# Attention as straight-line code, with v's window copied on GpSimd, zero rows written in two halves, and q/k transposes moved next to those of the probabilities

## The chip, the cores and the metric

One Trainium2 chip, of which the kernel uses one core. The time is the device time of one execution in microseconds, from 3 executions of the kernel before. The profile shows one further execution. Engines are called as the profile calls them: PE is TensorE (PEld its weight loads), DVE VectorE, ACT ScalarE, POOL GpSimd, SP SyncE. SPq rows are DMA issues of SP.

## The reference

q, k and v are 2 x 8 x 768 x 64 (batches, heads, positions, width of a head), fp32. Attention sees the first 8 positions and the last 96; its output goes through a soft mixture of 8 experts and then through a top-2 mixture of 8 experts.

```python
scores = scale * np.matmul(q, k.transpose(0, 1, 3, 2))
keep = is_global | is_local          # the first n_global keys, or one of the last n_local
scores = np.where(keep, scores - slopes * dist, -1000000000.0)
a = np.exp(scores - scores.max(-1)) ; a = a / (a.sum(-1) + 1e-09)
attn = np.matmul(a, v)
x = attn.transpose(0, 2, 1, 3).reshape(B * S, H * D)
x = moe_ref(x, phi, w1, w2)          # soft dispatch: 32 slots, 8 experts 512 -> 1024 -> 512
out = moe2_ref(x, w_gate, w_noise, noise, w1, w2)   # each token to 2 of 8 experts
```

## The kernel before, in words

The kernel has three stages, one behind the other: attention (to about 124 us), the soft layer (to about 195 us) and the top-2 layer. Only attention is edited; the others are touched through the loads of their weights.

**Attention.** A *pair* is two heads of one batch; there are 4 per batch (PAIRS), 8 in all (NPAIR). A pair has QB = 6 query blocks of 128 positions, and each block is one *unit*; UPB = 24 units make a batch. A block i reads 256 keys: its own 128 and 128 others, which are block 0 for i = 1, and for i of 2 and up the first 32 keys of all (GLOB) and the last 96 of block i-1. These "windows" of 256 are laid out by copying: kT by POOL (`window`, L561), v by loading it twice from memory. `load_v` (L432) issues six DMAs per pair, three for each head: v_own (all six blocks), and into v_win the global rows (broadcast to four blocks) and the rows 32 to 127 of blocks 1 to 4.

A unit u goes through the engines so: PE multiplies q and k (`scores`, L1338); DVE adds the bias and takes the row maximum (L1005, in the profile CUSTOM_DVE_ANT_0); ACT takes the exponential and the row sum (L744); DVE adds a small constant to the sum (L1013) and takes the reciprocal (L1027); POOL multiplies the probabilities by it (L586); PE transposes them (`transpose_probs`, L1343, shown as line L1268); DVE copies the transposed ones out of PSUM (L1021); PE multiplies by v (`heads`, L1367 and L1370); ACT stores the result. The engines are staggered by hand: in the step for unit u, PE does

```python
scores(u)
transpose_probs(u - 3)
heads(u - 4)
prepare()        # only for i = 1, 2, 3: four of the twelve transposes of q and k for the next pair
```

and DVE does L1005 of u, L1013 of u-1, L1021 of u-3, L1027 of u-1, and for the first three pairs in two units each the bias of a later head (L907). POOL does L586 of each unit, and behind those of i = 1 and 2 its copies for kT's window (L568 and L569 with a small mark L536 before them; L572).

All four engines run these steps in a hardware loop over the batches (`Fori(0, B)`), 24 units per trip and 3 to 5 more steps in which the pipeline runs empty; waits compare with a register's value that depends on the trip. Semaphores carry the order.

**SP's queue.** SP issues all loads of this stage, in program order. After q and k of pairs 0 and 1 and v of pairs 0 and 1 it goes through p = -1 to 5: q and k of pair p+3 (once those of pair p+1 are transposed), v of pair p+2 (once pair p's heads are done, L470), one 2 MiB unit of expert weights (not for p = 3), and for p = 0 to 3 a quarter of the rows of `out` set to zero (L478), since the last layer adds into them. p = -1 loads small tables too. Behind these, from L489 on, come the other weight units, each once the data in its place is used up: two with the start of the last pair, one when x is transposed (L500), one when the soft layer's first product is done (L503), and the rest one by one.

## Time and profile before

| | |
|---|---|
| runs | 436.75, 436.78, 439.05 us; median 436.78 |
| the profiled execution, its own time | 437.14 us |
| its span | 435.3 us |
| mean granted clock of PE | 0.946 of 2.4 GHz |
| busy | PE 391.3, PEld 289.8, DVE 208.3, ACT 177.9, POOL 203.9 us |
| DMA | 91.48 MB, 210 GB/s over the span |

The span is the time from the first to the last instruction; the execution has 1.8 us more around it. Start times are us from the span's start. "Idle before" in brackets is the time that the engine stood before an instruction, and behind the arrow what ended it. "issue" is idle time that the profile gives to nobody. PE's busy time is modelled and covers some waiting inside the engine, so the distance between starts tells more than the busy time.

### The profile page before, as it was taken

What the parts mean: (1) busy time and instruction counts of PE and PEld (TensorE: products, weight loads), DVE (VectorE), ACT (ScalarE), POOL (GpSimd) and SP (SyncE); (2) the same over time, 40 slices, a digit from 0 to 9 for tenths busy, and PEclk for the clock granted to TensorE, in tenths of its full rate; (3) what the DMA queues carried; (4) which work ended last, traced back from release to release, by engine and by line L of the source; (5) the groups of instructions that cost most, each with busy time, mean ns of one, the idle gap of its engine ahead of it and who ended that gap; (6) DMA issues with size and microseconds to landing.
All of it is one profiled execution on the core that took longest, in us unless ns stands there. A gap on an engine that the chain in (4) does not pass through costs nothing.

```text
span 435.3 us, 9624 instructions
## 1 busy us (share of the span) xinstructions
PE 391.3 (90%) x3107; PEld 289.8 (67%) x3107; DVE 208.3 (48%) x712; ACT 177.9 (41%) x439; POOL 203.9 (47%) x398
## 2 busy tenths in 40 slices
PE   6899798699997988788699999999999999999980
PEld 6566455466664665644498787887887877878860
DVE  3689665567954020059635263632723625445210
ACT  2667466467622110036135262632723525445220
POOL 4565544345541020000524656567555665748673
PEclk9699989879999999869789999999999999999995
DMA  8879999997886999999264868775784752414333
GB/s 164 198 207 251 253 293 247 277 208 237 272 337 184 397 396 397 395 399 378 88 222 126 233 217 227 238 203 112 219 225 133 227 145 27 56 27 54 45 42 48
DMA packets 81990, 91.48 MB, mean 210 GB/s; under 512 B 51585, under 2 KB 51585, under 8 KB 81953
## 3 DMA queue, kind: packets, MB, share of 16 engines
q1 hardware_dynamic: 76368, 81.94, 57.8%
q0 software_dynamic: 5296, 9.05, 14.7%
q8 instruction: 22, 0.36, 0.3%
q14 instruction: 16, 0.12, 0.1%
q10 hardware_dynamic: 288, 0.00, 0.0%
HBM read 79.84 MB, written 11.14 MB: 209 GB/s over the span
## 4 chain that ended last, share of the span: by engine, by line
PE 45%; issue 21%; POOL 16%; DMA 11%; DVE 4%; ACT 2%; POOLq 1%; DVEq 0%; ACTq 0%
PE y_bank L1601 19%; POOL arena L586 10%; DMA weight_ring<-in_moe_w 10%; PE y_bank L1604 9%; PE bank L1592 5%; PE bank L1524 3%; PE bank L1268 2%; PE bank L1460 2%; POOL turn_mark L536 2%; PE bank L1539 1%; POOL out_rows L682 1%; ACT w_hi L697 1%; DMA counts_i<-in_n_local 1%; POOL arena L572 1%; DVE row_hot L1190 1%
## 5 line engine op out<-in xcount | busy, mean ns | idle before, releaser
L1601 PE MATMUL y_bank<-w_hi,hT_hi 128*128 128x512 f32 x224 | 91.9, 410 | 0.0
L1213 DVE SCALAR_TENSOR_TENSOR hT_lo<-bank,hT_hi 128x512 fp32r<-128x512 f32 x56 | 38.7, 691 | 107.3 <-ACT hT_hi L843 106.7
L1601 PE MATMUL y_bank<-w_lo,hT_hi 128*128 128x512 f32 x224 | 87.9, 392 | 0.0
L843 ACT ACTIVATE hT_hi<-bank 128x512 fp32r<-128x512 f32 x56 | 33.5, 598 | 106.1 <-PE y_bank L1604 103.2
L586 POOL TENSOR_TENSOR arena<-arena,row_inv 128x512 f32<-128x512 f32 (+1 forms) x48 | 49.4, 1032 | 51.2 <-DVE row_inv L1027 51.2
L536 POOL TENSOR_TENSOR turn_mark<-turn_mark 128x1 f32<-128x1 f32 x148 | 44.7, 306 | 59.3 <-ACT arena L861 29.5
L1604 PE MATMUL y_bank<-w_hi,hT_lo 128*128 128x512 f32 x224 | 60.4, 391 | 0.0
L744 ACT ACTIVATE arena<-arena,neg_max 128x256 f32<-128x256 f32 (+1 forms) x96 | 46.3, 482 | 26.3 <-DVE neg_max L1005 25.4
L682 POOL DMA_INDIRECT out_rows<-arena,add_row x28 | 44.6, 1591 | 14.2 <-issue 14.2
L1604 PEld LDWEIGHTS y_bank<-w_hi,hT_lo 128*128 128x128 f32 x224 | 42.1, 188 | 9.7
L1601 PEld LDWEIGHTS y_bank<-w_hi,hT_hi 128*128 128x128 f32 x224 | 43.0, 192 | 7.3
L1005 DVE CUSTOM_DVE_ANT_0 arena<-bank,arena 128x256 f32<-128x256 f32 (+1 forms) x96 | 34.5, 396 | 27.5 <-issue 27.2
L1601 PEld LDWEIGHTS y_bank<-w_lo,hT_hi 128*128 128x128 f32 x224 | 42.2, 189 | 7.4
L697 ACT ACTIVATE arena<-bank 128x512 f32<-128x512 f32 (+2 forms) x52 | 24.7, 498 | 34.9 <-PE bank L1268 21.9
L1338 PE MATMUL bank<-arena 64*128 64x256 f32 (+1 forms) x192 | 36.0, 445 | 1.9 <-DVE neg_max L1005 1.1
L646 POOL DMA_INDIRECT c_fetched<-c_rows,fetch_row x29 | 31.8, 1095 | 12.5 <-issue 12.3
L1592 PEld LDWEIGHTS bank<-c4T,g_stack 128*128 128x128 f32 x224 | 33.2, 195 | 6.3 <-issue 3.1
L1110 DVE TENSOR_TENSOR w_lo<-weight_ring,w_hi 128x512 fp32r<-128x512 f32 x56 | 36.1, 706 | 0.7
L1268 PE MATMUL bank<-ident,arena 128*128 128x128 f32 x157 | 26.9, 301 | 10.1 <-DMA arena<-in_k 7.7
L697 ACT ACTIVATE w_hi<-weight_ring 128x512 fp32r<-128x512 f32 x64 | 34.8, 622 | 0.0
L1268 PE MATMUL y_bank<-ident,arena 128*128 128x128 f32 x190 | 33.2, 296 | 1.2 <-POOL arena L586 1.1
L1592 PE MATMUL bank<-c4T,g_stack 128*128 128x128 f32 x224 | 32.6, 270 | 0.5 <-DVE c4T L1222 0.5
(200 smaller groups left out, 547.0 us busy)
## 6 DMA issues: line engine op xcount, KB each, us to landing
weight_ring<-in_moe_w SPq DMA_DIRECT2D x17, 2048.0 KB, 14.5
weight_ring<-in_moe_w SPq DMA_DIRECT2D x22, 1024.0 KB, 5.4
arena<-in_moe_w SPq DMA_DIRECT2D x4, 2048.0 KB, 9.5
arena<-in_q SPq DMA_DIRECT2D x16, 192.0 KB, 4.8
arena<-in_k SPq DMA_DIRECT2D x16, 192.0 KB, 5.0
arena<-in_v SPq DMA_DIRECT2D x16, 192.0 KB, 2.9
out_rows<-zero_row SPq DMA_DIRECT2D x4, 768.0 KB, 10.6
arena<-in_v SPq DMA_DIRECT2D x16, 96.0 KB, 3.1
```

Source lines behind the costliest of these rows:

```text
L536: g.tensor_tensor(turn_mark[:, turns[0]:turns[0] + 1], turn_mark[:, 0:1], turn_mark[:, 0:1], ALU.add)
L586: g.tensor_tensor(prob[u % 4][:, :, off:], prob[u % 4][:, :, off:], row_inv[:, u % 4, :].unsqueeze(2).to_broadcast([P, 2, WIN - off]), ALU ...
L682: pool.indirect_dma_start(out=out, out_offset=bass.IndirectOffsetOnAxis(ap=add_row[k][:, 0:1], axis=0), in_=y_sb[:, k], in_offset=None, bo ...
L697: return nc.scalar.activation(o, i, ACT.Copy)
L744: last = nc.scalar.activation(own, own, ACT.Exp, bias=neg_max[:, u % 2, h:h + 1], scale=-1.0, accum_out=row_sum[:, u % 4, h:h + 1])
L1110: vec.tensor_tensor(w_lo[e % 2][:, c, :], weights((1, 2, e))[:, c, :], w_hi[e % 2][:, c, :], ALU.subtract).then_inc(w_lo_stored, 1)
L1213: vec.scalar_tensor_tensor(hT_lo[:, own, :].rearrange("p f t -> p (f t)"), bank[half][:], 0.0, hT_hi[:, own, :].rearrange("p f t -> p (f t ...
L1268: return nc.tensor.transpose(o, i, ident[:])
L1338: last = mm(score_bank(u, h)[:, off:WIN], qT[s][own, i * P:(i + 1) * P], kT[s][own, i, off:], start=True, stop=True)
L1592: last = mm(bank[half][:, f * P:(f + 1) * P], g_stack[:, e, col:col + P], c4T[:], start=True, stop=True)
L1601: mm(y_of(i), hT_hi[:, n, :], w[e % 2][:, n, :], start=(n == 0 and w is w_hi), stop=False)
L1604: last = mm(y_of(i), hT_lo[:, n, :], w_hi[e % 2][:, n, :], start=False, stop=(n == FC - 1))
```

## The change

1. `load_v` is one DMA per pair, into v_own laid out by head; v_win is no longer loaded. A new `v_window` on POOL copies blocks 1 to 4 of v_own to v_win (behind L586 of i = 2), and then block 0's first 32 rows over rows 0 to 31 of the four (behind that of i = 3). PE waits for both before the heads product of block 2.
2. Zero rows are written in two halves, for p = 3 and p = 5, instead of four quarters for p = 0 to 3.
3. There is no loop over batches: the steps run from unit 0 to 47 (and 3 to 5 more) in one go, and waits compare with constants. The mark L536 of `window` drops out, since it is issued only when the value is a register's.
4. On PE, the q/k transposes stand between `transpose_probs` and `heads`, not behind `heads`.

```diff
@@ -376,6 +375,7 @@
         def bias_cols(i):
             return (0, P) if i == 0 else (P, WIN) if i == 1 else (P + WIN, WIN)
 
+        ZERO_AFTER = (PAIRS - 1, NPAIR - 3)
...
 
             def load_v(p):
                 b, hp = divmod(p, PAIRS)
-                for h in range(2):
-                    sp.dma_start(v_own[p % 2][:, :, h * HD:(h + 1) * HD],
-                                 v[b, 2 * hp + h].rearrange("(i p) d -> p i d", p=P)).then_inc(v_loaded[p % 2], 16)
-
-                    sp.dma_start(v_win[p % 2][0:GLOB, :, h * HD:(h + 1) * HD],
-                                 v[b, 2 * hp + h, 0:GLOB].unsqueeze(1).to_broadcast([GLOB, QB - 2, HD])
-                                 ).then_inc(v_loaded[p % 2], 16)
-                    sp.dma_start(v_win[p % 2][GLOB:P, :, h * HD:(h + 1) * HD],
-                                 v[b, 2 * hp + h].rearrange("(i p) d -> p i d", p=P)[GLOB:P, 1:QB - 1, :]
-                                 ).then_inc(v_loaded[p % 2], 16)
+                sp.dma_start(v_own[p % 2].rearrange("p h i d -> p (h i) d"),
+                             v[b, 2 * hp:2 * hp + 2].rearrange("h (i p) d -> p (h i) d", p=P)).then_inc(v_loaded[p % 2], 16)
...
                     load_v(p + 2)
                 if p in UNIT_AFTER:
                     load_unit(UNIT_AFTER.index(p))
-                if 0 <= p < ZERO_PARTS:
+                if p in ZERO_AFTER:
 
                     sp.wait_ge(zeros_made, 1)
-                    first, end = [TT * part // ZERO_PARTS for part in (p, p + 1)]
+                    part = ZERO_AFTER.index(p)
+                    first, end = [TT * n // len(ZERO_AFTER) for n in (part, part + 1)]
                     sp.dma_start(out.rearrange("(n p) d -> p n d", p=P)[:, first:end, :],
                                  zero_row[:].unsqueeze(1).to_broadcast([P, end - first, DM])).then_inc(rows_zeroed, 16)
                 if p < 0:
...
+            def v_window(p, part):
+
+                own, win = v_own[p % 2], v_win[p % 2]
+                if part == 0:
+                    pool.wait_ge(v_loaded[p % 2], V_DMAS * (p // 2 + 1))
+                    if p >= 2:
+
+                        pool.wait_ge(heads_ready, QB * (p - 1))
+                    g.tensor_copy(win, own[:, :, 1:QB - 1, :]).then_inc(v_win_ready, 1)
+                else:
+
+                    pool.wait_ge(v_win_ready, 2 * p + 1)
+                    g.tensor_copy(win[0:GLOB], own[0:GLOB, :, 0:1, :].to_broadcast([GLOB, 2, QB - 2, HD])).then_inc(v_win_ready, 1)
...
-                with g.Fori(0, B) as b:
-                    for u in range(UPB):
-                        pp, i = divmod(u, QB)
-                        off = P if i == 0 else 0
-                        pool.wait_ge(inv_ready, UPB * b + (u + 1))
-                        g.tensor_tensor(prob[u % 4][:, :, off:], prob[u % 4][:, :, off:],
-                                        row_inv[:, u % 4, :].unsqueeze(2).to_broadcast([P, 2, WIN - off]), ALU.mult).then_inc(probs_ready, 1)
-                        if 1 <= i <= 2:
-
-                            stored = 3 * PAIRS * b + (3 * (pp + 1) + 2)
-                            if pp + 1 < PAIRS:
-                                window((pp + 1) % 2, i - 1, stored)
-                            else:
-                                with g.If(b < B - 1):
-                                    window(0, i - 1, stored)
+                for u in range(UPB * B):
+                    p, i = divmod(u, QB)
+                    off = P if i == 0 else 0
+                    pool.wait_ge(inv_ready, u + 1)
+                    g.tensor_tensor(prob[u % 4][:, :, off:], prob[u % 4][:, :, off:],
+                                    row_inv[:, u % 4, :].unsqueeze(2).to_broadcast([P, 2, WIN - off]), ALU.mult).then_inc(probs_ready, 1)
+                    if 2 <= i <= 3:
+                        v_window(p, i - 2)
+                    if 1 <= i <= 2 and p + 1 < NPAIR:
+                        window((p + 1) % 2, i - 1, 3 * (p + 1) + 2)
...
-                    for u in range(UPB + 4):
-                        if u < UPB:
-                            scores(u)
-                        if 3 <= u < UPB + 3:
-                            transpose_probs(u - 3)
-                        if u >= 4:
-                            heads(u - 4)
...
+                for u in range(UPB * B + 4):
+                    if u < UPB * B:
+                        scores(u)
+                    if 3 <= u < UPB * B + 3:
+                        transpose_probs(u - 3)
+                    p, i = divmod(u, QB)
+                    if 1 <= i <= 3 and p + 1 < NPAIR:
+                        n = 3 * (p + 1) + i - 1
+                        if i == 1:
+                            pe.wait_ge(qk_loaded[(p + 1) % 2], QK_DMAS * ((p + 1) // 2 + 1))
+
+                        pe.wait_ge(qk_stored, n)
+                        transpose_qk((p + 1) % 2, i - 1, n)
+                    if u >= 4:
+                        heads(u - 4)
```

What this makes of the instructions, in three places. Line numbers of the new code differ by a few from those of the old.

SP, from q and k of pair 4 to those of pair 5 (p = 1 and the start of p = 2), before:

```order
L429 DMA arena<-in_q 128x6x64 x2
L429 DMA arena<-in_k 128x6x64 x2
L435 DMA arena<-in_v 128x6x64
L438 DMA arena<-in_v 32x4x64
L441 DMA arena<-in_v 96x4x64
L435 DMA arena<-in_v 128x6x64
L438 DMA arena<-in_v 32x4x64
L441 DMA arena<-in_v 96x4x64
L454 DMA weight_ring<-in_moe_w 128x8x512
L478 DMA out_rows<-zero_row 128x3x512
L429 DMA arena<-in_q 128x6x64 x2
L429 DMA arena<-in_k 128x6x64 x2
```

and now:

```order
L429 DMA arena<-in_q 128x6x64 x2
L429 DMA arena<-in_k 128x6x64 x2
L434 DMA arena<-in_v 128x12x64
L446 DMA weight_ring<-in_moe_w 128x8x512
L429 DMA arena<-in_q 128x6x64 x2
L429 DMA arena<-in_k 128x6x64 x2
```

Six v loads (`arena<-in_v`) became one, and the write of zero rows (`out_rows<-zero_row`) in front of the next q and k is gone.

PE, one unit with i = 1: scores (L1338; L1332 now), the transposes of the probabilities (into y_bank), those of q and k (into bank), heads (L1367, L1370; L1363, L1366). Before:

```order
L1338 MATMUL bank<-arena 128x256
L1336 REGISTER_ALU
L1338 MATMUL bank<-arena 128x256
L1343 REGISTER_ALU
L1268 MATMUL y_bank<-ident,arena 128x128 x4
L1367 MATMUL bank<-arena 64x128 x2
L1370 MATMUL bank<-arena 64x128 x2
L1387 REGISTER_ALU
L1268 MATMUL bank<-ident,arena 128x128 x4
L1332 REGISTER_ALU
L1336 REGISTER_ALU
L1338 MATMUL bank<-arena 128x256
```

and now:

```order
L1332 MATMUL bank<-arena 128x256 x2
L1263 MATMUL y_bank<-ident,arena 128x128 x4
L1263 MATMUL bank<-ident,arena 128x128 x4
L1363 MATMUL bank<-arena 64x128 x2
L1366 MATMUL bank<-arena 64x128 x2
L1332 MATMUL bank<-arena 128x256 x2
```

The q/k transposes moved in front of the heads product, directly behind the other transposes; the register arithmetic is gone.

POOL, L586 (L592 now) of i = 1, 2 and 3 and the copies between them, before:

```order
L586 TENSOR_TENSOR arena<-arena,row_inv 128x512
L565 REGISTER_ALU
L536 TENSOR_TENSOR turn_mark<-turn_mark 128x1
L568 COPY arena<-arena 128x128
L569 COPY arena<-arena 128x4x32
L585 REGISTER_ALU
L586 TENSOR_TENSOR arena<-arena,row_inv 128x512
L572 COPY arena<-arena 128x4x96
L585 REGISTER_ALU
L586 TENSOR_TENSOR arena<-arena,row_inv 128x512
```

and now:

```order
L592 TENSOR_TENSOR arena<-arena,row_inv 128x512
L561 COPY arena<-arena 128x128
L562 COPY arena<-arena 128x4x32
L592 TENSOR_TENSOR arena<-arena,row_inv 128x512
L575 COPY arena<-arena 128x512
L565 COPY arena<-arena 128x4x96
L592 TENSOR_TENSOR arena<-arena,row_inv 128x512
L579 COPY arena<-arena 32x512
```

The mark is gone; L575 stands behind the second L592 and in front of kT's copy L565 (L572 before), L579 behind the third.

## Rows read from the trace of the kernel before

**Rows 1.** The page, GB/s of all DMA in 40 slices of 10.9 us.
```profile
GB/s 164 198 207 251 253 293 247 277 208 237 272 337 184 397 396 397 395 399 378 88 222 126 233 217 227 238 203 112 219 225 133 227 145 27 56 27 54 45 42 48
```

**Rows 2.** The chain of waits, 50 to 92 us: start, length, what.
```profile
65.59 5.86 issue
```

**Rows 3.** Timeline of POOL, 9 to 125 us: start, length, line, operation, idle before.
```profile
41.24 1.54 POOL L586 TENSOR_TENSOR arena<-arena,row_inv 128x512 f32<-128x512 f32 x1 [1.10 <-DVE row_inv L1027]
...
51.74 0.61 POOL L586 TENSOR_TENSOR arena<-arena,row_inv 128x256 f32<-128x256 f32 x1 [0.77 <-DVE row_inv L1027]
...
62.61 1.04 POOL L586 TENSOR_TENSOR arena<-arena,row_inv 128x512 f32<-128x512 f32 x1 [0.96 <-DVE row_inv L1027]
64.42 2.04 POOL L586 TENSOR_TENSOR arena<-arena,row_inv 128x512 f32<-128x512 f32 x2 [0.77 <-DVE row_inv L1027]
...
78.75 1.04 POOL L586 TENSOR_TENSOR arena<-arena,row_inv 128x512 f32<-128x512 f32 x1 [0.77 <-DVE row_inv L1027]
...
82.37 0.61 POOL L586 TENSOR_TENSOR arena<-arena,row_inv 128x256 f32<-128x256 f32 x1 [0.77 <-DVE row_inv L1027]
...
95.62 1.04 POOL L586 TENSOR_TENSOR arena<-arena,row_inv 128x512 f32<-128x512 f32 x1 [0.95 <-DVE row_inv L1027]
...
101.04 0.61 POOL L586 TENSOR_TENSOR arena<-arena,row_inv 128x256 f32<-128x256 f32 x1 [0.77 <-DVE row_inv L1027]
...
104.14 0.29 POOL L568 COPY arena<-arena 128x128 f32<-128x128 f32 x1
...
106.14 0.50 POOL L572 COPY arena<-arena 128x384 f32<-128x384 f32 x1
107.58 1.04 POOL L586 TENSOR_TENSOR arena<-arena,row_inv 128x512 f32<-128x512 f32 x1 [0.94 <-DVE row_inv L1027]
109.39 1.04 POOL L586 TENSOR_TENSOR arena<-arena,row_inv 128x512 f32<-128x512 f32 x1 [0.77 <-DVE row_inv L1027]
...
113.00 0.61 POOL L586 TENSOR_TENSOR arena<-arena,row_inv 128x256 f32<-128x256 f32 x1 [0.77 <-DVE row_inv L1027]
```

**Rows 4.** Who waited for whom, PE, 12 to 125 us: total, times, longest.
```profile
PE bank L1268 <- DMA arena<-in_k: 6.8, 2, 3.8
```

**Rows 5.** Timeline of SP: its DMA issues from 38 to 56 us.
```profile
38.87 3.90 SPq L429 DMA_DIRECT2D arena<-in_q  x2
42.82 5.97 SPq L429 DMA_DIRECT2D arena<-in_k  x2
...
53.94 0.48 SPq L454 DMA_DIRECT2D weight_ring<-in_moe_w  x1
...
55.09 2.36 SPq L429 DMA_DIRECT2D arena<-in_q  x2
```

**Rows 6.** Busy time by stretch; last three: granted clock, DMA share, GB/s.
```profile
34.00:36.00 2.00, 1.94 (x22) 1.32 (x22) 2.00 (x13) 1.09 (x4) 1.23 (x2) 1.00 1.29 239
86.00:88.00 2.00, 2.00 (x9) 1.07 (x8) 0.44 (x4) 0.98 (x2) 0.00 (x0) 0.50 1.09 300
128.00:130.00 2.00, 1.99 (x18) 1.69 (x17) 1.97 (x6) 0.72 (x2) 0.00 (x0) 1.00 0.40 160
```

**Rows 7.** Timeline of PE: clean pair, and the start of the next stage.
```profile
101.29 0.66 PE L1268 MATMUL y_bank<-ident,arena 128*128 128x128 f32 x4
...
101.88 0.44 PE L1367 MATMUL bank<-arena 128*64 128x128 f32 x4
...
123.90 1.09 PE L1268 MATMUL bank<-ident,arena 128*128 128x128 f32 x8
```

**Rows 8.** Timeline of DVE in the clean pair.
```profile
105.99 0.42 DVE L1005 CUSTOM_DVE_ANT_0 arena<-bank,arena 128x256 f32<-128x256 f32 x1 [0.92 <-issue]
...
106.68 0.16 DVE L1013 TENSOR_SCALAR row_sum<-row_sum 128x2 f32<-128x2 f32 x1
...
109.67 0.79 DVE L1013 TENSOR_SCALAR row_sum<-row_sum 128x2 f32<-128x2 f32 x1
```

**Rows 9.** The chain of waits behind attention.
```profile
149.37 21.92 DMA weight_ring<-in_moe_w
```

More of the change, by code:

```diff
@@ L53, in attention_two_moe_layers @@
     FIRST = 3
-    ZERO_PARTS = 4
     ZEROED = 2 * 16
@@ new lines, in scores @@
+                def scores(u):
+                    p, i = divmod(u, QB)
+                    s, off = p % 2, P if i == 0 else 0
+                    if i == 0:
+                        pe.wait_ge(qk_stored, 3 * (p + 1))
+                    if i in (1, 2):
+                        pe.wait_ge(window_ready, 2 * p + i)
+                    for h in range(2):
+                        if 2 * u + h >= 3:
+                            pe.wait_ge(logits_ready, 2 * u + h - 2)
+                        own = slice(h * HD, (h + 1) * HD)
+                        last = mm(score_bank(u, h)[:, off:WIN], qT[s][own, i * P:(i + 1) * P],
+                                  kT[s][own, i, off:], start=True, stop=True)
+                    last.then_inc(scores_ready, 1)
@@ new lines, in heads @@
+                def heads(u):
+                    p, i = divmod(u, QB)
+                    s, hv = p % 2, u // HALF
+                    if i == 0:
+                        pe.wait_ge(v_loaded[s], V_DMAS * (p // 2 + 1))
+                    if i == 2:
+                        pe.wait_ge(v_win_ready, 2 * (p + 1))
+                    if i % HALF == 0:
+                        pe.wait_ge(out_bank_free, hv + 1)
+                    pe.wait_ge(probT_stored, u + 1)
+                    own = [slice(h * HD, (h + 1) * HD) for h in range(2)]
+                    o = bank[6 + hv % 2][:, i % HALF * P:(i % HALF + 1) * P]
+                    if i > 0:
+                        for h in range(2):
+                            mm(o[own[h], :], v_own[s][:, h, 0, :] if i == 1 else v_win[s][:, h, i - 2, :],
+                               probT[u % 2][:, h, 0, :], start=True, stop=False)
+                    for h in range(2):
+                        last = mm(o[own[h], :], v_own[s][:, h, i, :], probT[u % 2][:, h, 1, :], start=(i == 0), stop=True)
+                    last.then_inc(heads_ready, 1)
```

191 lines of the change are left out of this document (70 added, 121 removed).

## The prediction, made before the kernel was run

> **What bounds the kernel now.** I read the page first. Its slices show the kernel's two ways of using DMA: 160 to 340 GB/s in the first twelve, which are attention, and just under 400 from the fourteenth to the nineteenth, where weights stream [rows 1]. Which engine sets attention's pace the chain of waits tells: it goes through POOL's normalisation L586 and through issue time, and holds pieces with nothing but issue in them, this one of 5.86 us [rows 2]. So I used L586, six per pair of heads and 48 in all, as the clock of the attention stage. I write M(p,i) for the one of pair p, query block i.
>
> In the POOL timeline the reader is to look at starts only [rows 3]. An undisturbed pair, the seventh (p = 6), takes 113.00 - 101.04 = 11.96 us. Three places are longer:
> - M(3,0) to M(3,3): 62.61 - 51.74 = 10.87, against 107.58 - 101.04 = 6.54 in the clean pair. Loss **4.33 us**.
> - M(5,0) to M(5,3): 95.62 - 82.37 = 13.25 against 6.54. Loss **6.71 us**.
> - M(3,4) to M(4,4), which holds the end of the loop's first trip: 78.75 - 64.42 = 14.33 against 11.96. Loss **2.37 us**.
>
> The first two have one cause. PE waits twice for the DMA of k, 6.8 us together [rows 4], and just after the second wait the granted clock is 0.50 for a while, the lower level of 1.2 GHz [rows 6], so part of the loss is a slow PE. Why k is late stands in SP's timeline [rows 5]: the q loads of two successive pairs are issued at 38.87 and 55.09, 16.2 us apart, while PE needs a pair each 12. Between them SP stands in the k issues for 5.97 us, since weights and zero rows lie in front of them, and then issues six v loads until the weight unit at 53.94, 5.1 us.
>
> How much DMA time a cycle needs: short packets (256 bytes, q, k and v) run at 239 GB/s [rows 6] and weights at 398 GB/s [rows 1]. Before, a cycle is 0.79 MB of q and k plus 0.66 MB of v (6.1 us), 2.10 MB of weights (5.3) and 0.79 MB of zeros (2.0): 13.4 us, over the 12 of a pair, and the rest of the 16.2 is DMA that waits for SP's issues.
>
> **The change, part by part.**
>
> *v loads.* Twelve issues for two pairs become two. Per pair 0.66 MB becomes 0.39 MB, 1.1 us less DMA time; SP gives up 5.1 us of issuing for a single issue. *Zero rows.* They leave the cycles of pairs 0 to 2. The first half (1.57 MB, 4.0 us) goes behind pair 3's v, where no weight unit is loaded; the second behind v of the last pair and the sixth unit, where no q or k is left to load. The cycles now need: 5.0 + 5.3 = 10.3 us; with the first half 5.0 + 4.0 = 9.0; the last 1.7 + 5.3 + 4.0 = 11.0. All are under 12. Each q/k load can start about 1 us after M(p,0) and is wanted first at M(p+1,4), 11.96 + 8.35 = 20.3 us behind M(p,0); behind 1.7 + 5.3 it needs about 11. I take both k waits as gone: **-11.04 us**. SP also comes 6 us earlier through its opening list, which nothing on the path waits for; that is costed at nothing, and with its cover gone it would still only help. What is late next in these places is the POOL-DVE cycle below.
>
> *No loop over batches.* PE, DVE, ACT and POOL no longer drain after 24 units. The whole boundary goes: **-2.37 us**. The register arithmetic ahead of waits also goes. The profile does not count it as busy, and an engine can do it while it would wait anyway, so I cost it at nothing; the waits are the cover. The mark L536 on POOL goes too; it lies in a unit that PE paces, so nothing again.
>
> *Order on PE.* In three units of each of seven pairs, four q/k transposes now follow those of the probabilities. A group of four lasts 0.66 and the next group starts 0.59 after it (101.29 to 101.88), so two groups cost 1.18; eight in a row last 1.09, so 1.02 less the same overlap of 0.07 [rows 7]. Those units are paced by PE: DVE stands 0.92 us before L1005 at 105.99, which reads what PE has just computed [rows 8]. I take (1.18 - 1.02) x 21 = **-3.4 us**. From below the bound is nothing. From above, a pair in which PE never held anything up would be five units of 1.04 + 0.77 and one of 0.61 + 0.77, 10.43 us, 1.53 under 11.96 and for seven pairs 10.7; I am near the lower row, since it is the one that measures transposes. The heads product, now 0.6 later, feeds only a store and frees a buffer two units on.
>
> *Copies on POOL.* Each pair gains a copy of 128x512 (L575 of the new code) and one of 32x512 (L579). POOL has one-input copies in rows: 128x128 in 0.29, 128x384 in 0.50 [rows 3], so 512 columns are an estimated 0.61, and I take the 32-partition one as dear. They stand in gaps that POOL has between two M, 0.94 us before M(6,3) and 0.77 in other units. But the gap is not free. A steady unit is M's 1.04 plus 0.77 = 1.81 us, and the 0.77 is DVE: L1013, the PSUM copy L1021 and the reciprocal. L1013, a 128x2 operation, takes 0.16 beside an idle POOL and 0.79 at 109.67, where it ends at 110.46, POOL's M at 110.43 [rows 8]. So it is held while POOL works. In the clean pair L572 follows M(6,2) at 106.14, so this M ends there; two PE units earlier by 0.16 make it 105.82, and the new copy ends at 106.43. L1013 is ready at 106.68 less the 0.48 that three such units gave: 106.20. It is held for 0.23, and with the start-up of a copy I say 0.28 us per pair, **+2.2 us** for eight. Behind M(p,3) I take that L1013, waiting since M began, gets in at M's end, and the copy is hidden beside L1021: nothing. Bounds: nothing at all, since all lies in idle time, to 1.22 us per pair = 9.8, if both copies stand in the cycle in full. PE's product of block 2 now waits for the second copy, ready about 0.6 after M(p,3), when PE reaches it.
>
> The Trainium skill, SBUF — State Buffer, section "SBUF: two separate sides", says that the pair of ports shared by DVE and GpSimd is an exclusive lock held for a whole instruction. The 0.79 us row agrees. By that rule alone, if POOL's next instruction took the lock first each time, the sum would carry +9.8 where I put +2.2; that is the first rival.
>
> *Behind attention.* PE's transposes of x begin at 123.90 [rows 7]. From there PE, DVE and ACT run a chain to 149.37, which then waits 21.92 us for a weight [rows 9]. The loads concerned start only when x is transposed or a part of the soft layer is done; before them DMA idles (busy for 0.40 of a stretch [rows 6]). So that stream starts with the end of attention, and so does the whole rest. I pass the gain on in full.
>
> Sum: -11.04 - 2.37 - 3.4 + 2.2 = **-14.6 us**. The profiled execution took 437.14 (span 435.3); less 14.6 it is 422.5. The median of the runs is 0.36 below that execution, so I forecast **422.2 us**.
>
> **Rivals.**
> 1. *POOL is in the cycle in full.* +9.8 instead of +2.2: 429.8 us. For it: the held L1013, and that window copies L568, L569 and L572 stand on the same engine. Against: L1013 waits for one instruction only in every row, and a waiting request should be served between two. Chance 0.12.
> 2. *A k wait remains.* Late loads are cured only if SP gets past the weights in time; if the larger one stays, 422.2 + 6.7 = 428.9. Against: the 12 - 10.3 us spare per cycle. Chance 0.07.
> 3. *The change shortens attention and not the kernel.* If the weight stream behind it were bound by all bytes since the start, it would end when it does now: 436.8 us. Against: the idle DMA ahead of it. Chance 0.04.
> 4. *Slower.* The copies have 64-column runs and one reads a broadcast row in 32 partitions; if POOL needs for each what its slowest 512-column instruction took, 1.54 us at 41.24 [rows 3], both in the cycle, that is 3.08 x 8 = 24.6 on 437.14 - 16.8 = 420.3: 444.9, or 444.6 by the median. It decides from 16.8 / 8 = 2.1 us per pair. Chance 0.04, since copies in rows are at a third of that.
>
> **How the numbers follow.** The forecast has 0.73. Its own range is 418.5 (POOL free, and PE gaining 1.5 more of the 7.3 that its bound leaves) to 426 (half of POOL's bound). To hold 8 in 10 I go up over rival 2 to **429**, short of rival 1. A measurement of this kernel tells 0.5% (2.2 us) from no change. Forecast and rivals 1 and 2 are faster: 0.92. Rival 3 is the same: 0.04. Rival 4 is slower: 0.04.
>
> **What would show it.** Right: no wait of PE for in_k after 12 us; M intervals without one above 3 us; pairs of about 11.8; attention over near 109 us instead of 124; q issues 12 us apart; the weight wait behind it as long as now. Wrong: M(p,3) to M(p,4) above 1.9 (rival 1); granted clock below 1 after 20 us within attention (rival 2); first weight wait longer by the gain (rival 3); L575 or L579 above 1 us (rival 4).

## The result, and the profile after

The changed kernel takes **423.78 us** (median of 4 executions, 422.46 to 424.33) against 436.76 for the kernel before, run beside it (4 executions, 435.69 to 439.05). The ratio is 0.969, with a 95% interval of 0.965 to 0.974. The forecast was 422.2 with 418.5 to 429.0. The profiled execution of the changed kernel took 424.33, its span is 422.5 (before: 437.14 and 435.3), so the two profiles differ by 12.8 us. One of the nine executions of loop_only below (437.5 us) was in a slower state and is left out of its time and ratio.

The page of the changed kernel: busy time by engine, the granted clock, and DMA's GB/s in 40 slices, now of 10.6 us.

```profile
PE 383.5 (91%) x3107; PEld 287.6 (68%) x3107; DVE 209.8 (50%) x712; ACT 176.5 (42%) x439; POOL 211.6 (50%) x407
...
PEclk9699999999999998897799999999999999999995
...
GB/s 166 263 163 293 268 282 274 235 203 352 339 228 404 396 396 397 396 390 102 240 125 232 169 221 221 237 146 146 235 130 135 245 131 40 48 28 57 53 38 46
```

The stretch at about 400 GB/s begins in the 13th slice, at some 127 us, instead of the 14th of 10.9 us, at some 142 [rows 1], and behind the second slice attention has no slice of lower clock (a stretch at 0.50 was in [rows 6]). The timeline of POOL, which answers to [rows 3] (L592 is the old L586, L561, L562 and L565 the old window copies, L575 and L579 the new copies of v), one steady pair:

```profile
86.00 0.62 POOL L592 TENSOR_TENSOR arena<-arena,row_inv 128x256 f32<-128x256 f32 x1 [0.77 <-DVE row_inv L1024]
87.71 1.04 POOL L592 TENSOR_TENSOR arena<-arena,row_inv 128x512 f32<-128x512 f32 x1 [1.09 <-DVE row_inv L1024]
...
89.72 1.04 POOL L592 TENSOR_TENSOR arena<-arena,row_inv 128x512 f32<-128x512 f32 x1 [0.50 <-PE bank L1366]
90.70 0.61 POOL L575 COPY arena<-arena 128x512 f32<-128x512 f32 x1
91.25 0.51 POOL L565 COPY arena<-arena 128x384 f32<-128x384 f32 x1
92.08 1.04 POOL L592 TENSOR_TENSOR arena<-arena,row_inv 128x512 f32<-128x512 f32 x1 [0.32 <-DVE row_inv L1024]
93.07 0.60 POOL L579 COPY arena<-arena 32x512 f32<-32x512 f32 x1
93.89 1.04 POOL L592 TENSOR_TENSOR arena<-arena,row_inv 128x512 f32<-128x512 f32 x1 [0.22 <-DVE row_inv L1024]
...
97.51 0.62 POOL L592 TENSOR_TENSOR arena<-arena,row_inv 128x256 f32<-128x256 f32 x1 [0.77 <-DVE row_inv L1024]
```

A steady pair takes 97.51 - 86.00 = 11.51 us; before it took 11.96. The eight pairs begin at 13.91, 27.61, 39.73, 51.63, 62.99, 74.50, 86.00 and 97.51, and none of the later ones is longer than 12.12 us; before, M(5,0) to M(6,0) took 18.67 [rows 3]. M(3,4) to M(4,4), where the loop's boundary was, is 70.88 - 59.37 = 11.51 us too. Both copies last 0.6 us, the one of 32 partitions as long as the one of 128.

In the list of who waited for whom, PE from 12 to 125 us, the row of [rows 4] is gone; DMA is not in it at all. Its head is:

```profile
PE bank L1431 <- DVE arena L1060: 1.1, 1, 1.1
PE bank L1332 <- DVE neg_max L1002: 1.0, 1, 1.0
PE bank L1263 <- ACT arena L699: 0.9, 1, 0.9
```

The timeline of SP, which answers to [rows 5]:

```profile
32.61 1.42 SPq L429 DMA_DIRECT2D arena<-in_q  x2
34.07 6.80 SPq L429 DMA_DIRECT2D arena<-in_k  x2
...
44.45 4.19 SPq L429 DMA_DIRECT2D arena<-in_q  x2
...
57.08 1.30 SPq L429 DMA_DIRECT2D arena<-in_q  x2
...
68.32 2.08 SPq L429 DMA_DIRECT2D arena<-in_q  x2
```

The q loads of successive pairs are 11.8, 12.6 and 11.2 us apart instead of 16.2: SP now keeps PE's pace. It still stands for up to 6.80 us in the k issues. But now it also has to wait for PE; who waited for whom, SP from 30 to 84 us:

```profile
SPq L434 <- PE bank L1366: 11.9, 5, 3.2
```

The next v load waits for PE's heads. Between the end of a k issue and the next v load lie 2.5, 1.7, 1.6 and 3.0 us in four cycles in a row (the first is 34.07 + 6.80 = 40.87 to 43.33); in the kernel before, the same list is empty.

Attention ends earlier, and then part of the gain is given back. The first product of the soft layer (L1404, L1416 in the code before) starts at 109.44 instead of 124.92, that is **15.5 us** earlier; the first product of the top-2 layer's down projection (L1589, before L1601) at 205.37 instead of 222.20, 16.8 earlier; the end comes 12.8 earlier. So the top-2 layer takes 217.1 us from there instead of 213.1. The stretch ahead of it, from the soft layer's first product to this one, took 97.3 us before and 95.9 now; over all profiles below it lies between 95.9 and 98.1, in an order that no edit explains, so the extra 1.4 us of gain there can't be credited to the change. What PE waits for in the top-2 layer, in the two kernels (total, times, longest; first the changed kernel from 205 us on, then the kernel before from 205 us on, where the first two rows lie ahead of that layer's first product at 222.20):

```profile
PE bank L1263 <- POOL c L670: 4.6, 4, 1.8
```

```profile
PE bank L1268 <- ACT c L697: 2.8, 2, 1.9
PE bank L1572 <- DVE row_hot L1190: 2.1, 4, 0.6
PE bank L1268 <- POOL c L668: 1.0, 1, 1.0
```

POOL's copy to c waits for a gather of rows (c_fetched), which is a DMA. The timeline of POOL, changed kernel, at one of the four places:

```profile
245.01 1.09 POOL L648 DMA_INDIRECT c_fetched<-c_rows,fetch_row  x1 [0.20 <-issue]
...
251.77 0.18 POOL L529 TENSOR_TENSOR turn_mark<-turn_mark 128x1 f32<-128x1 f32 x1 [2.84 <-DMA c_fetched<-c_rows,fetch_row]
251.90 0.28 POOL L670 COPY c<-c_fetched 128x128 f32<-128x128 f32 x1
```

The gather is issued at 245.01 and can be used at 251.77. SP's issues of three weight loads last from 240.21 to 251.91 there (11.70 us in one row), so the gather shares the DMA engines with them. (The Trainium skill, DMA: Bandwidth & Descriptors, section "Queues, rings and completion order", says that each DMA engine takes turns packet by packet between its queues; a gather would then be slowed by weights under way and not stand behind all of them. No run here shows the order of packets.) Whether the wait for gathers is what makes the top-2 layer longer was then tested; that the weight loads are what slows a gather was not.

### The profile page after: what moved, and what is told of

It is laid out like the page before. It is cut to its first block, busy times and chain, and to the rows that moved or that the text cites. A ratio compares the mean times of both kernels' runs of the same rounds, so it can differ in the third digit from the quotient of the medians.

```text
span 422.5 us, 9149 instructions
## 1 busy us (share of the span) xinstructions
PE 383.5 (91%) x3107; PEld 287.6 (68%) x3107; DVE 209.8 (50%) x712; ACT 176.5 (42%) x439; POOL 211.6 (50%) x407
## 3 DMA queue, kind: packets, MB, share of 16 engines
q0 software_dynamic: 5296, 9.05, 15.1%
## 4 chain that ended last, share of the span: by engine, by line
PE 48%; issue 18%; DVE 15%; DMA 7%; POOL 6%; ACT 3%; DVEq 1%; POOLq 0%; ACTq 0%
PE y_bank L1589 18%; PE y_bank L1592 9%; DMA weight_ring<-in_moe_w 5%; PE bank L1580 4%; DVE arena L1002 4%; PE bank L1263 3%; DVE row_sum L1010 3%; PE bank L1448 3%; PE y_bank L1484 3%; PE bank L1512 3%; POOL turn_mark L529 2%; POOL out_rows L684 2%; ACT w_hi L699 2%; DVE row_inv L1024 1%; PE bank L1527 1%
## 5 line engine op out<-in xcount | busy, mean ns | idle before, releaser
L1589 PE MATMUL y_bank<-w_hi,hT_hi 128*128 128x512 f32 x224 | 92.0, 411 | 0.0
L1589 PE MATMUL y_bank<-w_lo,hT_hi 128*128 128x512 f32 x224 | 87.9, 392 | 0.0
L529 POOL TENSOR_TENSOR turn_mark<-turn_mark 128x1 f32<-128x1 f32 x141 | 41.9, 301 | 61.4 <-ACT arena L858 29.5
L592 POOL TENSOR_TENSOR arena<-arena,row_inv 128x512 f32<-128x512 f32 (+1 forms) x48 | 49.6, 1034 | 29.4 <-DVE row_inv L1024 27.3
L1589 PEld LDWEIGHTS y_bank<-w_hi,hT_hi 128*128 128x128 f32 x224 | 43.1, 193 | 7.3
L1589 PEld LDWEIGHTS y_bank<-w_lo,hT_hi 128*128 128x128 f32 x224 | 42.4, 189 | 7.4
L648 POOL DMA_INDIRECT c_fetched<-c_rows,fetch_row x29 | 31.8, 1097 | 12.9 <-issue 12.8
L1332 PE MATMUL bank<-arena 64*128 64x256 f32 (+1 forms) x192 | 33.8, 422 | 1.8 <-DVE neg_max L1002 1.0
L699 ACT ACTIVATE arena<-bank 128x512 f32<-128x512 f32 (+2 forms) x52 | 24.3, 491 | 20.2 <-PE bank L1263 11.5
L1018 DVE COPY arena<-y_bank 128x512 f32<-128x512 f32 (+1 forms) x48 | 30.5, 636 | 1.7 <-PE y_bank L1263 1.7
## 6 DMA issues: line engine op xcount, KB each, us to landing
arena<-in_moe_w SPq DMA_DIRECT2D x4, 2048.0 KB, 10.6
out_rows<-zero_row SPq DMA_DIRECT2D x2, 1536.0 KB, 11.2
```

Source lines behind the costliest of these rows:

```text
L529: g.tensor_tensor(turn_mark[:, turns[0]:turns[0] + 1], turn_mark[:, 0:1], turn_mark[:, 0:1], ALU.add)
L592: g.tensor_tensor(prob[u % 4][:, :, off:], prob[u % 4][:, :, off:], row_inv[:, u % 4, :].unsqueeze(2).to_broadcast([P, 2, WIN - off]), ALU ...
L699: return nc.scalar.activation(o, i, ACT.Copy)
L1589: mm(y_of(i), hT_hi[:, n, :], w[e % 2][:, n, :], start=(n == 0 and w is w_hi), stop=False)
```

## The experiments

Twelve kernels. The table has what their readings rest on: time is the median of 4 to 11 executions and the ratio that to the kernel before on the same chip; the other columns are of each one's profile. The kernels ran on several chips, so ratios compare better than times; a difference of two ratios is known to 0.6 or 0.7% (some 3 us), and each row has one profile only. "Rest" is from POOL's first normalisation of the second pair to that of the last unit (M(1,0) to M(7,5)); the first pair is left out for a reason that comes below. "Tail" is from the first product of the down projection of the top-2 layer to the end.

```
                time    ratio [95%]            pair 0  rest   waits of PE    tail
                                                              k     gather
before          436.8                          13.42   93.3   6.8   1.0      213.1
changed         423.8   0.969 [0.965, 0.974]   13.70   77.5   0     4.6      217.1
undo_order      425.7   0.979 [0.973, 0.985]   12.53   80.8   0     3.5      215.7
undo_zeros      427.3   0.981 [0.976, 0.986]   13.70   83.9   3.2   2.6      214.9
undo_v          425.7   0.977 [0.972, 0.982]   11.46   81.6   3.0   1.9      214.2
undo_vz         432.8   0.997 [0.993, 1.000]   13.69   87.6   6.9   3.0      215.0
loop_only       431.4   0.991 [0.987, 0.994]   13.41   86.2   4.1   3.6      216.1
v_twice         429.2   0.984 [0.980, 0.988]   13.88   82.9   0     3.9      216.2
warm_start      424.2   0.973 [0.969, 0.978]   12.25   77.2   0     3.8      216.4
delay_a         428.3   0.984 [0.980, 0.989]   11.73   77.3   0     2.6      215.0
delay_b         432.1   0.993 [0.989, 0.996]   13.00   77.2   0     0        212.6
two_fetch       419.9   0.968 [0.964, 0.972]   13.43   77.2   0     0.6      212.4
before_two      432.3   0.995 [0.992, 0.998]   13.42   89.6   4.2   0        211.6
two_warm        418.6   0.962 [0.959, 0.966]   11.73   77.2   0     1.0      212.9
```

**The order on PE**, undone alone (undo_order):

```diff
                         scores(u)
...
+                    if u >= 4:
+                        heads(u - 4)
                     p, i = divmod(u, QB)
                     if 1 <= i <= 3 and p + 1 < NPAIR:
...
-                    if u >= 4:
-                        heads(u - 4)
```

> The changed kernel with one part undone: PE's q/k transposes stand again behind the heads product instead of beside the transposes of the probabilities. By the prediction (0.16 us in each of 21 units) it is 3.4 us slower than the changed kernel's 423.8, so about 427.2; in the POOL timeline a clean pair goes from 11.50 back towards 12.0. Rival: the trace of the changed kernel shows the order worth 0.15 us in three units of a pair but the end of attention to the end of the kernel passes on a part alone; then 425 to 426. If the order does nothing for the cycle (POOL and DVE pace it), 423.8.

A steady pair takes 12.08 us instead of 11.50. The two groups of transposes in one unit, first in the changed kernel, then in undo_order:

```profile
85.99 0.66 PE L1263 MATMUL y_bank<-ident,arena 128*128 128x128 f32 x4
86.49 0.60 PE L1263 MATMUL bank<-ident,arena 128*128 128x128 f32 x4
87.02 0.44 PE L1363 MATMUL bank<-arena 128*64 128x128 f32 x4
```

```profile
86.25 0.66 PE L1263 MATMUL bank<-ident,arena 128*128 128x128 f32 x4
86.84 0.70 PE L1332 MATMUL bank<-arena 64*128 64x256 f32 x4
87.47 0.66 PE L1263 MATMUL y_bank<-ident,arena 128*128 128x128 f32 x4
88.06 0.44 PE L1363 MATMUL bank<-arena 128*64 128x128 f32 x4
```

Side by side they take 87.02 - 85.99 = 1.03 us, apart 0.59 + 0.59 = 1.18: the prediction's 1.02 and 1.18. The rest takes 80.8 instead of 77.5: 3.3 us, as the prediction had it (3.4). By the medians 2.0 of it show in the time; by the ratios the two kernels differ by 4.1 us (0.9 to 7.3), so the time alone does not size it. The first pair happened to be 1.2 us shorter in this profile, and the tail 1.4 shorter; both vary as much between kernels with the same order below.

**The zero rows** in quarters again (undo_zeros), **the v loads** six per pair again with no copies on POOL (undo_v), and **both** (undo_vz):

```diff
-        ZERO_AFTER = (PAIRS - 1, NPAIR - 3)
+        ZERO_AFTER = (0, 1, 2, 3)
```

```diff
-                sp.dma_start(v_own[p % 2].rearrange("p h i d -> p (h i) d"), ...)
+                for h in range(2):
+                    sp.dma_start(v_own[p % 2][:, h], ...)
+                    sp.dma_start(v_win[p % 2][0:GLOB, h], ...)
+                    sp.dma_start(v_win[p % 2][GLOB:P, h], ...)
...
-                    if 2 <= i <= 3:
-                        v_window(p, i - 2)
```

> The changed kernel with the zero rows in four quarters behind the v loads of pairs 0 to 3 again. By the prediction's bytes the cycle of a pair needs 5.0 + 5.3 + 2.0 = 12.3 us of DMA time against a pair of 11.5, so k comes somewhat later from pair to pair, but each k load has some 9 us of slack before it is wanted: PE waits for k not at all or for under 2 us, total 423 to 426. Rival A: the zeros are what made k late, so both waits come back nearly in full: 423.8 + 11 = 434.8 less what the v loads spare. Rival B: neither matters alone: 423.8.

> The changed kernel with six v loads per pair on SP and no v copies on POOL, as before; zero rows, order of the transposes and the missing loop as changed. By the prediction a cycle needs 6.1 + 5.3 = 11.4 us of DMA time and SP gives 5.1 us of it to issuing v: the sum of a cycle is near 12 to 13 and one k wait of PE returns, 2 to 5 us; against it the POOL copies are gone, which the sum priced at 2.2: 424 to 427. Rival A: SP's issuing of v is the main cause, both waits return, 11 us: 432 to 435. Rival B: with the zeros out of the way k is never late, and only the price of the copies shows: 421.6.

> The changed kernel with both DMA parts undone (six v loads per pair and no copies on POOL, zero rows in four quarters), the new order on PE and no loop. Theory: a cycle of SP needs 15 us as in the kernel with only the loop removed (15.1, 15.6), and PE's waits for k come to 7 to 12 us, more than the 3.2 and 3.0 of the kernels with one of the two undone taken together; total 430 to 434. Rival, the two parts cure the same wait and undoing both costs no more than undoing one: 427 to 428.

PE's waits for k, from 12 to 125 us, of undo_zeros, undo_v and undo_vz:

```profile
PE bank L1263 <- DMA arena<-in_k: 3.2, 2, 2.5
```

```profile
PE bank L1268 <- DMA arena<-in_k: 3.0, 2, 2.0
```

```profile
PE bank L1268 <- DMA arena<-in_k: 6.9, 3, 4.0
```

Each part alone brings back about half of the waits, both together all of them; in the rest it is 6.4, 4.1 and 10.1 us, so the two nearly add up. In the medians it is 3.5, 1.9 and 9.0 us. The zeros alone cost more than the 0 to 2 us of wait that I had expected; the other two times lie where I had expected them. Both parts are needed, and neither could be dropped. How they work is in SP's timeline. The q issues of undo_vz:

```profile
36.03 4.73 SPq L429 DMA_DIRECT2D arena<-in_q  x2
...
51.59 3.26 SPq L429 DMA_DIRECT2D arena<-in_q  x2
...
67.25 4.84 SPq L429 DMA_DIRECT2D arena<-in_q  x2
...
83.30 2.04 SPq L429 DMA_DIRECT2D arena<-in_q  x2
```

They are 15.8 us apart on average. In undo_zeros it is 14.1 (33.20, 48.02, 61.49, 75.43), in undo_v 12.9 (36.65, 48.69, 62.36, 75.33). The v part is thus worth 1.7 us of a cycle and the zeros 2.9; 15.8 less both is 11.2, under the 11.5 of a pair. That SP waits for PE's heads 1.6 us and more in each cycle of the changed kernel says the same, that there is some spare time. It can't be sized exactly: the prediction's 1.7 us was of DMA time, and SP's waits in undo_v and undo_zeros (3.1 and 3.0 us from 30 to 84) make their cycles a little longer than DMA asks. The zeros took 0.6 us of issuing per cycle and 2.9 of the cycle, so what they cost is mainly the moving of their bytes and not their issues. The v part took off five issues and 0.27 MB at once, and which of the two counted no run separates.

**The loop** (loop_only) has the three parts above undone, so what is left of the change is the code without a loop, and the arrangement of the v buffers in memory, which my expectation did not mention.

> The kernel before with the loop over batches written out and nothing else changed (six v loads, zero quarters, old order of transposes). By the prediction only the 2.37 us of the boundary between the trips go: 436.8 - 2.4 = 434.4, with both waits of PE for k still there. Rival: the first trip of a loop also holds back loads and the fetching of code, so that more than the boundary goes, or k of pair 4 is wanted 2.4 us earlier and the second k wait grows by as much, so that nothing is gained: 436.8.

The ratio gives 4.1 us less than before (2.5 to 5.7), not 2.4. The waits for k are 4.1 us instead of 6.8 in its profile, and its q issues are 15.1 and 15.6 us apart, against 16.2 and 16.3 in the kernel before and 16.6 twice in before_two, which has the same attention. So SP's cycle is longer with the loop, though SP is not in it; why is not settled. How much of it reaches PE varies: before_two has 4.2 us of these waits and a rest of 89.6, the kernel before 6.8 and 93.3, so two profiles of the same attention differ by 3.7 us. Compared with undo_vz, which differs from it by the order on PE alone, loop_only is no slower (86.2 and 87.6 us of rest): while k is late, the order on PE shows no gain, as far as one profile of each can tell.

**The copies on POOL**, each made twice (v_twice):

```diff
                     g.tensor_copy(win, own[:, :, 1:QB - 1, :]).then_inc(v_win_ready, 1)
+                    pool.wait_ge(v_win_ready, 4 * p + 1)
+                    g.tensor_copy(win, own[:, :, 1:QB - 1, :]).then_inc(v_win_ready, 1)
...
                     g.tensor_copy(win[0:GLOB], ...).then_inc(v_win_ready, 1)
+                    pool.wait_ge(v_win_ready, 4 * p + 3)
+                    g.tensor_copy(win[0:GLOB], ...).then_inc(v_win_ready, 1)
```

> The changed kernel with each of POOL's two v copies per pair made twice, one behind the other: two more copies of 0.61 us per pair. Up to here a steady pair lasts 11.50 us with the copies and 11.50 with six v loads and no copies on POOL, so the copies lie in idle time and not, as predicted, 0.28 us per pair in the cycle. Theory hidden in the slack: POOL is idle about 0.77 to 0.94 us before each of its normalisations, one copy fills it nearly, two of 1.2 us do not fit: a steady pair grows by 0.3 to 1.2 us, total 426 to 433. Rival, POOL has slack over a whole pair and DVE is never held for more than one instruction: pairs stay near 11.5, total 423.8. Rival, the price is a start-up of each copy: 0.28 us per pair more, 426.

The single copies are free in a steady pair: 11.50 us with them, and 11.51 in undo_v, which has none. In the second and third pair, where DVE also builds a bias, the changed kernel's 12.12 and 11.90 stand against 11.69 and 11.70, so some 0.2 us each, more in the second. Twice as many copies cost 0.68 us in a steady pair (12.18) for 1.2 us of POOL, and some 5.4 in all, both in the rest and by the medians. PE now waits for the last of them; who waited for whom, PE from 12 to 125 us:

```profile
PE bank L1367 <- POOL arena L583: 4.4, 8, 0.6
```

That is 0.55 us in each pair. So there was room for one copy in each of the two places, and hardly for more. How DVE gets on beside them shows in its timeline in the changed kernel:

```profile
91.08 0.26 DVE L1010 TENSOR_SCALAR row_sum<-row_sum 128x2 f32<-128x2 f32 x1
...
92.67 0.48 DVE L1010 TENSOR_SCALAR row_sum<-row_sum 128x2 f32<-128x2 f32 x1
```

L1010 (the old L1013) is wanted from 91.08 on and ends at 91.34, while POOL's L575 ends at 91.31 and L565 follows without a gap. The second ends at 93.15, M at 93.12, and L579 follows. In both cases DVE's instruction ends with the one running on POOL and not with the next, which was ready: it is held by one instruction and passes ahead of the other. The Trainium skill, SBUF — State Buffer, section "SBUF: two separate sides", has the lock held for a whole instruction; these rows agree. Had POOL gone first each time, which was the first rival, M(p,3) to M(p,4) would be over 1.9 us; it is 93.89 - 92.08 = 1.81.

**The opening.** Pair 0 lasts between 11.46 and 13.88 us, in an order that no edit outside the opening explains: 13.70 in the changed kernel and 11.73 in delay_a, which is the same code up to there. In the windows of the changed kernel the granted clock is 0.50 of full speed, the lower level of 1.2 GHz, from 16 to 20 us (columns: stretch, length, busy time of PE, PEld, DVE, ACT and POOL, clock, DMA share, GB/s):

```profile
16.00:20.00 4.00, 4.00 (x16) 2.37 (x17) 1.44 (x10) 2.25 (x7) 2.68 (x5) 0.50 1.15 310
```

Ahead of that PE stood idle three times, for 0.86, 0.99 and 0.91 us. warm_start fills these with matmuls of the identity into a bank that nobody uses yet:

```diff
+                    if u == 0:
+                        keep_warm(7, bank[7])
...
+                        if 2 * u + h == 3:
+                            keep_warm(8, bank[7])
...
+                        if u == 2:
+                            keep_warm(7, bank[7])
```

> The changed kernel with 22 idle matmuls of the identity in three places of the opening where PE waits (0.86, 0.99 and 0.91 us in the trace of the changed kernel). In that trace the granted clock is 0.50 from about 15 to 21 us and the first pair lasts 13.70 us; in the kernel with six v loads the clock stayed at 1.00 and the first pair lasted 11.46. Theory: PE's idle time in the opening is what lets the clock fall; kept busy it stays at 1.00, the first pair lasts 11.5 to 12.4, attention ends up to 2.2 us earlier, total 421.6 to 422.8. Rival: the fall comes from something else (DMA traffic, or chance); the clock falls all the same and the total is 423.8 or, where the idle matmuls outlast the waits, 424.

The clock stayed at 1.00, but one call is two matmuls, so the waits were overfilled: the first normalisation came at 15.7 us instead of 13.9, and nothing was gained (424.2 us). two_warm below does it with the right number.

**Is a shift passed on?** delay_a and delay_b put idle matmuls between attention and the next stage:

```diff
             pe.wait_ge(out_bank_free, HALVES * B)
+            keep_warm(24)
             for t in range(2):
                 transpose_x(t)
```

> The changed kernel with 24 idle matmuls of the identity (0.11 us each, 2.6 us) on PE between attention and the transposes of x: a pure shift of everything behind attention. Theory of the prediction, a shift is passed on in full: 423.8 + 2.6 = 426.4. Rival: how much is passed on depends on how gathers of rows and bursts of weight loads meet in the top-2 layer, where PE waited 4.6 us for gathered rows in the changed kernel against 1.0 in the kernel before; then anything between 422 and 427, and in the trace that wait of PE changes by about what the total misses.

> As the run before with 48 idle matmuls, 5.3 us. Passed on in full: 429.1. Rival as there: the shift at the end differs from that at the transposes of x by 1 to 4 us, with the wait of PE for gathered rows changed by as much.

Here too a call is two matmuls, and the delays were 5.5 and 10.8 us. In the profile of delay_b L1404 starts at 119.70, 10.3 later than in the changed kernel, and L1589 at 215.86, 10.5 later, but the end comes only 6.0 later, and PE's wait for gathered rows has gone from 4.6 us to none. In the profile of delay_a, whose first pair was shorter by 2.0, the numbers are 3.2, 4.1 and 1.9, with 2.6 us of waits. In these profiles a shift is passed on in full to the top-2 layer and not through it. Both profiles are the shortest execution of their kernel, though. By the medians 4.5 of the 5.5 us and 8.3 of the 10.8 arrive, by the ratios 6.6 and 10.2 (each to within some 3 us), and the executions of delay_b alone lie between 430.2 and 433.6. So the times do not show that a part is swallowed as a rule; the profiles show that it is in some executions.

The table shows where it goes. In all fourteen profiles the tail less the wait for gathered rows is between 211.6 and 212.6 us, while the tail itself runs from 211.6 to 217.1. But for 1 us, that wait is what the top-2 layer gives or takes.

**Without that wait.** two_fetch and before_two give the gathered rows two buffers, so that each gather is issued a tile earlier, in the changed kernel and in the kernel before:

```diff
-            fetch(0)
+            fetch(0, 0)
+            fetch(1, 1)
...
-                pool.wait_ge(c_arrived, 16 * i + 16)
+                pool.wait_ge(c_arrived[k], 16 * j + 16)
...
-                fetch(i + 1)
+                fetch(i + 2, k)
```

> The changed kernel with two buffers for the gathered rows of c in the top-2 layer, so that each gather is issued one tile earlier. In all ten profiles so far the stretch from the first product of the top-2 layer's down projection (L1589 in the changed kernel) to the end is 211.7 to 212.6 us plus PE's wait for POOL's copy of gathered rows, which is 0.0 to 4.6. Theory: that wait is what swallowed part of the gain; with it gone the stretch is 212.3 us and the total 423.8 - 4.6 + 0 to 1 = 419 to 420. Rival: the gathers are late because the DMA engines are shared with the weight loads, and an earlier issue only moves the wait to the weights or to the scatter: 423 to 424.

> The kernel before with the same two buffers for gathered rows and nothing else. Its profile had 1.0 us of that wait. Theory: 435.9 - 1.0 = 435, and the distance to the changed kernel with two buffers is the whole of what attention gained, some 15 to 16 us. Rival: the distance stays at 12 to 13 us, and the gain is lost elsewhere.

PE's waits in two_fetch from 205 us on are one row:

```profile
PE bank L1266 <- POOL c L672: 0.6, 1, 0.6
```

The tail is 212.4 us and the time 419.9 (419.5 to 421.6), 3.9 under the changed kernel and with no execution in common with its range. It ran on another chip, though, and the ratios to the kernel before, which itself varies by 2%, do not separate the two; the profile's tail, 4.7 us shorter, is the firmer number. before_two gains 2.3 us (1.0 to 3.5) on the kernel before. The distance between the two is 12.4 us by medians and 11.3 by their spans, and not the 15 to 16 that I expected: the tails differ by only 0.8, but before_two's attention had fewer k waits than the profile I had worked from, and its first product (L1404 of the changed kernel) starts at 121.29, 12.3 after that of two_fetch. So with the gather wait nearly out of both kernels the change is worth no more than with it in (13.0 us by the medians). The profile of before that I had worked from was a long one in attention (a rest of 93.3 us against 89.6).

**Both** (two_warm): two_fetch, with 3, 4 and 3 calls in the opening.

> The kernel with two buffers for gathered rows (419.9 us), and 10 calls of the identity matmul in the three waits of PE in the opening. One call is two matmuls of 0.12 us, which the first try overlooked: its 22 calls took 5.6 us of PE and moved the first normalisation from 13.9 to 15.7 us, though the granted clock stayed at 1.00 and the first pair fell from 13.7 to 12.25 us. Theory, idle time in the opening lets the clock fall: with waits filled and not overfilled the first normalisation stays near 13.9 to 14.2 us, the clock at 1.00, the first pair takes 11.5 to 12.3, total 418 to 419. Rival: PE is still idle for part of the three waits or the fall has another cause; clock at 0.50 for some us, total 419.9 or a little more.

The same stretch as above now reads

```profile
16.00:20.00 4.00, 4.00 (x33) 2.53 (x32) 3.65 (x17) 2.95 (x11) 3.50 (x7) 1.00 1.11 311
```

The first normalisation starts at 13.87, the first pair lasts 11.73 us instead of 13.43, and the time is **418.6 us** (417.2 to 419.1), ratio 0.962 (0.959 to 0.966): 5.2 us under the changed kernel by the medians and 3.0 by the ratios. It is the fastest version measured. Of the twelve profiles in which PE idles in the opening, the clock fell in ten; undo_v and delay_a kept it up with the same idle times. In the two with idle times filled it did not fall. This speaks for idle time as what allows the fall, without forcing it; two profiles do not prove it.

## Why the prediction was right, and where it was not

- **k waits, -11.04: right.** They are gone, and the zeros and v parts together cause it: undone together they cost 10.1 us of the rest (undo_vz). I put 13.4 us of DMA time in a cycle of 16.2 and gave the remainder to DMA waiting for SP's issues. The windows of before bear on that, 20 us and two short ones inside it:

```profile
40.00:60.00 20.00, 16.89 (x133) 10.57 (x132) 13.35 (x65) 11.36 (x39) 9.68 (x15) 0.91 0.98 278
```

```profile
52.00:54.00 2.00, 0.38 (x3) 0.39 (x4) 0.00 (x0) 0.00 (x0) 0.35 (x1) 1.00 0.68 134
54.00:56.00 2.00, 2.00 (x10) 1.15 (x9) 0.48 (x4) 0.99 (x3) 0.00 (x0) 0.53 0.61 124
```

  Over 20 us the share is 0.98, at 278 GB/s, where my two rates for short packets and weights apart [rows 1, 6] would give 324 for the mix (4.34 MB in 13.4 us). That looks like DMA that waits for nobody, but the share does not say so: it adds up the times of packets, which overlap (1.29 in [rows 6]), and the changed kernel has 1.02 at 253 GB/s in the same window while SP waits for PE. From 52 to 56 us, while the last of the six v loads are issued and just after, DMA does run low, as I had assumed. How much of the 2.8 us was SP's issuing, and how much a mix that moves more slowly than its parts, stays open. My byte sums for the single steps (1.1 for v, 2.0 for the zeros) measured 1.7 and 2.9, so they were lower bounds.
- **Loop boundary, -2.37: gone, with more.** The boundary itself measured as forecast (M(3,4) to M(4,4) is a plain pair); loop_only gave 4.1 us (2.5 to 5.7), the excess with an unsettled cause in SP's cycle.
- **Order on PE, -3.4: right.** 3.3 us in the rest, 0.58 in a steady pair where I had 0.48; 1.03 us for two groups side by side where I had 1.02; but no gain shows while k is late.
- **Copies on POOL, +2.2: too much.** They are free in a steady pair; the held L1010 lasts 0.26 and not 0.39 us, and the intervals around it make up for the 0.1. The assumption that each takes 0.6 us and that DVE gets in between two POOL instructions was right.
- **Attention in sum:** 14.6 forecast, 15.5 measured at L1404 between the two profiles, and 12.3 between those of before_two and two_fetch, which differ in attention by the same edits. That the first figure is so near is partly luck: the k waits of the old attention came to 6.8 us in one profile and 4.2 in the other, and I worked from the first.
- **"I pass the gain on in full": this step failed** between the two profiles. It held up to 205 us, where the gain was 16.8, and not through the top-2 layer, where the tail grew by 4.0 us, 3.6 of them more waiting for gathered rows, and took it to 12.8. I had followed the chain of waits to the first weight (21.92 us; the changed kernel has one of 21.37 in that place) and had not looked beyond. With the wait taken out the changed kernel runs at 419.9 (two_fetch). That the total still came within 1.6 us of the forecast is luck in part: 0.9 us more in attention and 1.4 in the stretch behind it, which varies by itself, stood against the 4.0.
- **The range.** Its upper row, 426 from half of POOL's bound, does not come out of my numbers: 4.9 in place of 2.2 on 422.2 is 424.9. The forecast does not rest on it.
- **Rivals.** POOL in the cycle: no, M(p,3) to M(p,4) is 1.81. A k wait that remains: no, with about 1.6 us or more to spare in each cycle. The weight stream takes the gain: no. Slower: no, the copies take 0.6 us.

## What to carry to other kernels

A sum of bytes over rates of pure stretches is a lower bound for a mix: here the steps were worth about one and a half times their sums. And a DMA share near 1 over a long window does not show that DMA is the limit: look at short windows inside it, and at what the issuing engine waits for. When two parts relieve the same resource, undo each alone and both: either alone may show half and both everything. And before passing a gain to the end, look in every later stage for waits on DMAs with little slack; their sum changed here by 4.6 us with nothing but the time of arrival.

## What the hardware did that I had not expected

- Gathers of 128 rows, issued one tile ahead beside weight loads, took from under 4 us (253.36 to 256.99) to 8.6 (318.31 to 326.90) to be usable. PE's waits for them came to between 0 and 4.6 us in kernels with identical code for that stage, on top of a tail that is otherwise constant within 1.0 us.
- With a DMA share near 1 from 40 to 60 us, short packets, weights and zero rows mixed moved at 278 GB/s in the kernel before and at 299 in loop_only (share 1.04), short packets and weights at 253 in the changed kernel (1.02), against 239 and 398 for short packets and weights alone.
- A copy of 32 partitions by 512 fp32 on POOL takes 0.60 us, one of 128 partitions 0.61.
- The clock fell to 0.50 in the opening of some kernels and not of others that have the same idle times of PE there (0.9 us three times). With those filled it did not fall in either of two kernels.
